# A gated recurrence whose outputs are made already turned: values stationary in blocks of 32 columns

**Profiler page.** How to read it: one execution, slowest core, us unless ns; L and a number is a source line. 1 busy time by engine, 2 the same in 40 slices (tenths; PEclk the granted TensorE clock), 3 DMA queues, 4 the chain that set the end, 5 groups by cost and what they waited for, 6 DMA issues and landing times.

```text
span 551.2 us, 13968 instructions
## 1 busy us (share of the span) xinstructions
PE 530.5 (96%) x5924; PEld 499.7 (91%) x5924; DVE 383.9 (70%) x696; ACT 288.0 (52%) x591; POOL 132.0 (24%) x88
## 2 busy tenths in 40 slices
PE   3999999999999999999999999999999999999997
PEld 1799779998889997899988899999999999999997
DVE  5988888888798777865768778585447645474434
ACT  5767787556875558733568755233234234232311
POOL 2031064065500035200032348212211212022110
PEclk9999999999999999999999999999999999999999
DMA  8967022081210520002600000311021201220032
GB/s 287 329 201 285 1 59 60 2 310 36 60 32 4 200 117 2 2 2 95 253 1 2 1 1 1 80 50 43 1 60 27 87 1 29 59 87 0 2 86 87
DMA packets 24833, 41.96 MB, mean 76 GB/s; under 512 B 3264, under 2 KB 15552, under 8 KB 24384
## 3 DMA queue, kind: packets, MB, share of 16 engines
q1 hardware_dynamic: 24768, 41.04, 23.1%
HBM read 31.46 MB, written 4.72 MB: 66 GB/s over the span
## 4 chain that ended last, share of the span: by engine, by line
PE 83%; ACT 7%; DVE 6%; issue 1%; DMA 1%; SPq 1%
PE bank L1341 18%; PE bank L1343 18%; PE bank L1342 18%; ACT prob L786 5%; PE bank L1359 5%; PE bank L1557 5%; PE bank L1494 4%; PE bank L1442 4%; PE bank L1406 3%; PE bank L1449 3%; PE bank L1429 2%; PE bank L1592 1%; DVE gate L930 1%; DVE nmax L1186 1%; ACT probT L825 1%
## 5 line engine op out<-in xcount | busy, mean ns | idle before, releaser
L1341 PE MATMUL bank<-wt_h,z_h 128*128 128x384 f32 x288 | 97.0, 337 | 0.0
L1343 PE MATMUL bank<-wt_h,z_l 128*128 128x384 f32 x288 | 96.7, 336 | 0.0
L1342 PE MATMUL bank<-wt_l,z_h 128*128 128x384 f32 x288 | 96.4, 335 | 0.0
L786 ACT ACTIVATE prob<-bank,nmax 128x384 f32<-128x384 f32 (+5 forms) x96 | 60.3, 638 | 20.7 <-DVE nmax L1186 20.7
L569 POOL TENSOR_TENSOR trig<-trig,x 128x768 f32<-128x768 f32 x18 | 33.4, 1855 | 142.4 <-ACT trig L681 142.4
L1186 DVE TENSOR_REDUCE nmax<-bank 128x1 f32<-128x384 f32 (+5 forms) x96 | 54.9, 616 | 10.0 <-PE bank L1500 5.3
L1023 DVE TENSOR_SCALAR turns<-bank 128x384 int32<-128x384 f32 x22 | 12.2, 555 | 68.1 <-PE bank L1343 68.1
L1341 PEld LDWEIGHTS bank<-wt_h,z_h 128*128 128x128 f32 x288 | 54.0, 188 | 0.3 <-issue 0.3
L1343 PEld LDWEIGHTS bank<-wt_h,z_l 128*128 128x128 f32 x288 | 54.1, 188 | 0.0
L1342 PEld LDWEIGHTS bank<-wt_l,z_h 128*128 128x128 f32 x288 | 54.0, 187 | 0.0
L1557 PE MATMUL bank<-probT,Vm 128*64 128x128 f32 x672 | 42.0, 276 | 0.7 <-DVE probT L1206 0.2
(11 more groups left out here) (180 smaller groups left out, 1385.2 us busy)
## 6 DMA issues: line engine op xcount, KB each, us to landing
gate<-fT SPq DMA_DIRECT2D x12, 384.0 KB, 3.2
q<-qT SPq DMA_DIRECT2D x12, 384.0 KB, 5.5
k<-kT SPq DMA_DIRECT2D x12, 384.0 KB, 6.1
wt_raw<-w_tok SPq DMA_DIRECT2D x6, 768.0 KB, 9.1
uT<-xb SPq DMA_DIRECT2D x64, 72.0 KB, 2.0
out<-uT SPq DMA_DIRECT2D x24, 192.0 KB, 2.3
V<-v SPq DMA_DIRECT2D x3, 1152.0 KB, 10.7
gate<-fT SPq DMA_DIRECT2D x3, 512.0 KB, 4.9
```

The source lines that it names most:

```text
L786: nc.scalar.activation(prob[:, m % 2, r, at], bank[r][:, at], ACT.Exp, bias=nmax[:, m, k:k + 1], accum_out=den[:, m // 2, which, e:e + 1]) ...
L1341: nc.tensor.matmul(o, a_h, b_h, start=start, stop=False)
L1342: nc.tensor.matmul(o, a_h, b_l, start=False, stop=False)
L1343: return nc.tensor.matmul(o, a_l, b_h, start=False, stop=stop)
```

**Starting point.**

| | us |
|---|---|
| median of 3 runs | 555.48 |
| lowest, highest | 553.83, 558.01 |
| the profiled execution | 552.95 |
| its span | 551.2 |
| TensorE (PE) busy | 530.5 (96%) |
| VectorE (DVE) busy | 383.9 (70%) |
| ScalarE (ACT) busy | 288.0 (52%) |
| GpSimd (POOL) busy | 132.0 (24%) |

**Computes.**

```python
# stage 1: B, H, S, D = 4, 8, 768, 48
f = 1.0 / (1.0 + np.exp(-f_logit))
for t in range(S):
    state = f[:, :, t, :, None] * state + np.einsum('bhd,bhe->bhde', k[:, :, t], v[:, :, t])
    y[:, :, t] = np.einsum('bhd,bhde->bhe', q[:, :, t], state)
x = y.transpose(0, 2, 1, 3).reshape(B, S, H * D)            # (4, 768, 384)
# stage 2: 4 experts of width 64, the best 2 per token
logits = x @ w_gate
for e in range(E):
    q, k, v = x @ wq[e], x @ wk[e], x @ wv[e]
    a = softmax(causal(scale * q @ k.T))
    out += mask_e * w_e * (a @ v @ wo[e])
# stage 3
theta = x @ w_theta                                         # x is now the output of stage 2
u = x + w_tok_r @ (x * cos(theta)) + w_tok_i @ (x * sin(theta))
out = u + relu(u @ w_ch)
```

**Modification.** The operands of the output matmuls are exchanged: 32 columns of `V` or of the state `S` are the weights, and 128 tokens of `Am` or of the queries move past them. The output is then x turned, with channels on the partitions. The 384 channels are 12 blocks of 32; block b is written to quarter b % 4 of the partitions and to column group b // 4. `V` is laid out with 16 zero columns between the two heads of a pair, so that a block which two heads share can be summed in two products. ScalarE copies a chunk's bank twice, as the high part `xT_h` and in full as `xt` (in the first batch the high parts are made from `xt`, later on); VectorE makes `xT_l` from SBUF, after the branch. The transposes of x and their bank ring are gone. In the first batch the low parts of `wvg` go from GpSimd to VectorE, and those of `wqk` are made in four pieces. The step-by-step branch goes through a buffer in DRAM.

```diff
-RING_X, RING_QK, RING_V = NT, 8, NT
+RING_QK, RING_V = 8, NT
+BLOCK = 32
+PAIR_V = 2 * HD + 16
+VW = PAIRS * PAIR_V
+def parts_of(block):
+    p, n = divmod(block, 3)
+    even, odd = p * PAIR_V + n * BLOCK, p * PAIR_V + HD + (n - 1) * BLOCK
+    return [(2 * p, even)] * (n < 2) + [(2 * p + 1, odd)] * (n > 0)
...
# GpSimd, first batch
-            pool.wait_ge(w_hi, 3)
-            pool.wait_ge(judged, 1)
-            lo(wvg_l[:, :, 0:256], wv_raw, wvg_h[:, :, 0:256], wvg_lo)
-            lo(wvg_l[:, :, 256:260], graw[:, :, :], wvg_h[:, :, 256:260], wvg_lo)
+            pool.wait_ge(w_hi, 1)
+            pool.wait_ge(x_lo, NT)
             pool.wait_ge(clamped, gates(1, PAIRS))
-            lo(wqk_l[:, :, :], staged(W_QK, 1536), wqk_h[:, :, :], wqk_lo)
+            for m in (0, 2, 1, 3):
+                at = slice(m * P, (m + 1) * P)
+                lo(wqk_l[:, :, at], staged(W_QK, 1536)[:, :, at], wqk_h[:, :, at], wqk_lo)
...
# ScalarE
+                def made(c):
+                    return ps(out_bank(c))[:, 0:D].rearrange("p (c t) -> p c t", c=NC)
+                def x_high(c):
+                    act.wait_ge(x_copied, upto(it, NT, c + 1))
+                    nc.scalar.copy(xT_h[:, :, tile(c)], xt[:, :, tile(c)]).then_inc(x_hi, 1)
...
                             act.wait_ge(y_done, upto(it, NT, c))
-                            nc.scalar.copy(xn[:, c - 1, :], ps(out_bank(c - 1))[:, 0:D]).then_inc(x_copied, 1)
+                            if it >= 1:
+                                nc.scalar.copy(xT_h[:, :, tile(c - 1)], made(c - 1)).then_inc(x_hi, 1)
+                            nc.scalar.copy(xt[:, :, tile(c - 1)], made(c - 1)).then_inc(x_copied, 1)
...
-                    if n < RING_X:
-                        nc.scalar.copy(xT_h[:, :, n * P:(n + 1) * P],
-                                       ps(ring_bank(it, n))[:, 0:D].rearrange("p (c t) -> p c t", c=NC)).then_inc(ring_hi, 1)
...
# VectorE, behind the branch
+                for n in range(NT):
+                    x_low(n)      # waits for x_hi and x_copied; xT_l = xt - xT_h, x_lo + 1
...
-                for n in range(RING_X):
-                    dve.wait_ge(ring_hi, upto(it, SPLIT, n + 1))
-                    lo(xT_l[:, :, n * P:(n + 1) * P], ps(ring_bank(it, n))[:, 0:D].rearrange("p (c t) -> p c t", c=NC),
-                       xT_h[:, :, n * P:(n + 1) * P], ring_free)
...
# VectorE, first batch, in chunk NT - 2
+                            lo(wvg_l[:, :, 0:256], wv_raw, wvg_h[:, :, 0:256], wvg_lo)
+                            lo(wvg_l[:, :, 256:260], graw[:, :, :], wvg_h[:, :, 256:260], wvg_lo)
...
# TensorE, outputs(c)
-                    for p in range(PAIRS):
-                        for h in (2 * p, 2 * p + 1):
-                            for own in halves_of:
-                                mm = nc.tensor.matmul(ps(out_bank(c))[own, h * HD:(h + 1) * HD],
-                                                      Am[:, c % 2, slot(h) // P, own], V[:, c, h * HD:(h + 1) * HD],
-                                                      start=c == 0 or h % 2 == 0, stop=c == 0, skip_group_check=True)
-                        if c >= 1:
-                            for own in halves_of:
-                                mm = nc.tensor.matmul(ps(out_bank(c))[own, 2 * p * HD:(2 * p + 2) * HD],
-                                                      q[:, p, c * P + own.start:c * P + own.stop],
-                                                      S[:, c % 2, p, :], start=False, stop=True, skip_group_check=True)
+                    products = [[(block, n) for block in range(quarter, D // BLOCK, 4)
+                                 for n in range(len(parts_of(block)) + (c >= 1))] for quarter in range(4)]
+                    for turn in range(max(len(own) for own in products)):
+                        for quarter in range(4):
+                            for block, n in products[quarter][turn:turn + 1]:
+                                p, parts = block // 3, parts_of(block)
+                                dst = ps(out_bank(c))[quarter * BLOCK:(quarter + 1) * BLOCK, block // 4 * P:(block // 4 + 1) * P]
+                                if n < len(parts):
+                                    h, at = parts[n]
+                                    mm = nc.tensor.matmul(dst, V[:, c, at:at + BLOCK], Am[:, c % 2, slot(h) // P, :], start=n == 0,
+                                                          stop=c == 0 and n + 1 == len(parts), skip_group_check=True)
+                                else:
+                                    mm = nc.tensor.matmul(dst, S[:, c % 2, p, block % 3 * BLOCK:(block % 3 + 1) * BLOCK],
+                                                          q[:, p, queries], start=False, stop=True, skip_group_check=True)
...
# TensorE, rings
-                        for c in range(NC):
-                            mm = nc.tensor.transpose(dst[:, c * P:(c + 1) * P], xn[:, n, c * P:(c + 1) * P], ident[:, :])
...
+                        pe.wait_ge(x_lo, upto(it, NT, n + 1))      # before the value product of tile n
```

More of the change, by code:

```diff
@@ L37 @@
 PI_IN = float(np.nextafter(np.float32(np.pi), np.float32(0)))
-RING_X, RING_QK, RING_V = NT, 8, NT
-FIRST_V, FIRST_QK = RING_X, RING_X + RING_V
-RING = RING_X + RING_V + RING_QK
+RING_QK, RING_V = 8, NT
+FIRST_QK = RING_V
+RING = RING_V + RING_QK
 FIRST_JOB = 6
-SPLIT = RING_X + RING_QK
 def qk_of(n):
@@ L56, in ring_bank, with head_at @@
         return n - FIRST_QK
-    return n % 4 if it > B - 2 else (0, 1, 2, 3, 7, 5, 4, 6, 0, 1, 2, 3)[n]
+    return n % 4 if it > B - 2 else (0, 1, 2, 3, 7, 5)[n]
+BLOCK = 32
+PAIR_V = 2 * HD + 16
+VW = PAIRS * PAIR_V
+def head_at(h):
+    return h // 2 * PAIR_V + h % 2 * (HD + 16)
+def parts_of(block):
+    p, n = divmod(block, 3)
+    even, odd = p * PAIR_V + n * BLOCK, p * PAIR_V + HD + (n - 1) * BLOCK
+    return [(2 * p, even)] * (n < 2) + [(2 * p + 1, odd)] * (n > 0)
 TILES = [(NT // 2 - 1 - n, NT // 2 + n) for n in range(NT // 2)]
@@ L240, in build @@
         k = sb("k", [P, PAIRS, T], where=inputs_ctx, side="right")
-        V = sb("V", [P, NT, D], where=inputs_ctx, side="right")
+        V = sb("V", [P, NT, VW], where=inputs_ctx, side="right")
         def s1(name, shape, dt=F32):
@@ L264, in build @@
         recurrence_ctx = ExitStack()
-        xn = sb("xn", [P, NT, D], where=recurrence_ctx)
+        xt = sb("xt", [P, NC, T], where=recurrence_ctx)
         recurrence_ctx.close()
@@ L353, in build @@
         slow_blank, slow_v_in, slow_in, slow_exp = sem("slow_blank"), sem("slow_v_in"), sem("slow_in"), sem("slow_exp")
-        slow_step, slow_turn, slow_pair = sem("slow_step"), sem("slow_turn"), sem("slow_pair")
+        slow_step, slow_pair, slow_back, slow_hi = (sem(n) for n in ("slow_step", "slow_pair", "slow_back", "slow_hi"))
         v_in, v_first = sem("v_in"), sem("v_first")
@@ L366, in build @@
         ring_done, ring_hi, ring_free = sem("ring_done"), sem("ring_hi"), sem("ring_free")
+        x_hi, x_lo = sem("x_hi"), sem("x_lo")
         routed, route_exp = sem("routed"), sem("route_exp")
@@ L636, in step_by_step @@
                         settle(act, ticks)
-                    act.wait_ge(slow_pair, (pair + 1) * 16)
+                    for h in range(2):
+                        act.dma_start(slow_x.rearrange("(p h e) t -> p h e t", h=2, e=HD)[bass.ds(p, 1), h, :, :].rearrange(
+                            "p e t -> (p e) t"), slow_y[64 * h:64 * h + HD, :]).then_inc(slow_pair, 16)
+                    act.wait_ge(slow_pair, (pair + 1) * 32)
                     settle(act, ticks)
+                for c in range(NC):
+                    act.dma_start(xt[:, c, :], slow_x[c * P:(c + 1) * P, :]).then_inc(slow_back, 16)
+                act.wait_ge(slow_back, upto(it, 16 * NC, 16 * NC))
+                settle(act, ticks)
             def hi(dst, src, s):
@@ L720, in _, with tile @@
             for it in range(B):
+                def tile(c):
+                    return slice(c * P, (c + 1) * P)
+                def made(c):
[3 more added lines that the diff above has]
+                    nc.scalar.copy(xT_h[:, :, tile(c)], xt[:, :, tile(c)]).then_inc(x_hi, 1)
                 def recurrence_copies():
@@ L746, in recurrence_copies @@
                                 hi(wvg_h[:, :, 256:260], graw[:, :, :], w_hi)
+                            elif c == NT - 2:
+                                for n in range(NT - 2):
+                                    x_high(n)
                             elif c == NT - 1:
+                                x_high(NT - 2)
                                 exp_gates(1, (0, 1))
@@ L769, in _ @@
                 act.wait_ge(y_done, upto(it, NT, NT))
-                nc.scalar.copy(xn[:, NT - 1, :], ps(out_bank(NT - 1))[:, 0:D]).then_inc(x_copied, 1)
+                nc.scalar.copy(xt[:, :, tile(NT - 1)], made(NT - 1)).then_inc(x_copied, 1)
                 with act.If(is_steep > 0):
                     step_by_step(it)
```

(83 more changed lines are left out.)

12 lines of the change are left out of this document (5 added, 7 removed).

**Forecast.** TensorE, busy 96% of the span and without idle time where the change acts, was taken as the bound: 555.5 - 7.8 + 3 + 2 + 0.5 = 553, put at 552 us as some waiting may be hidden; range 546 to 562.

**Effect.** New time over old: 0.9881, so faster.

| | before | after |
|---|---|---|
| median us | 554.74 (4 runs, 553.83 to 558.01) | 548.62 (4 runs, 548.19 to 549.38) |
| profiled execution, us | 552.95 | 548.19 |
| its span, us | 551.2 | 546.5 |

The ratio of after to before is 0.9881, with a 95% interval of 0.9837 to 0.9924: 1.2% faster. The medians lie 6.1 us apart, the two profiled executions 4.8 and their spans 4.7; before's runs scatter more, and in later series its median was 554.1, 553.9 and 554.1. The traces account for the 4.7. (The table ahead of the change has the 555.48 of three runs; with the fourth the median is 554.74.)

A forecast was written before the change was run, and what follows sets the result against it.

The forecast's parts named there:

- The transposes, 7.8 us: On TensorE ahead of the value products: removing 18 transposes of x per batch, 1.94 us each batch, saves 7.8 us in four.
- The outputs, 3 us more: A chunk's output matmuls on TensorE: 56 records at about 31 ns, 1.75 us instead of 1.61, cost 3 us in all.
- The wait for the first low part, 2 us: Value products wait for VectorE's first low part of x: 0.4 us per batch, somewhat more in the first, 2 us back.
- Later giveback, 0.5 us: VectorE's later chain moves up less than TensorE does, which costs perhaps 0.5 us more.
- The way to slower, 592 us: Output blocks of 32 columns overlap no better than halves: 3.5 us per chunk, kernel near 592 us; slower by over 1%: 0.18.

**Why the prediction was right, and which terms were off.**

The kernel became 1.2% faster (554.7 to 548.6 us, ratio 0.9881) because TensorE, which had no idle time there, no longer turns x: 18 transposes in 1.9 to 2.4 us per batch are gone, the low parts that the next products need are ready when the outputs end, and the outputs in four quarters side by side cost almost nothing more. With only the transposes put back into the changed kernel it took 555.9 us, its span 554.1 instead of 546.5. That is the main cause, shown. The prediction said 552 us, with 546 to 562 as its range, and gave "within 1%" the larger chance (0.5) and "faster by over 1%", which came, 0.32. The mechanism was right; that the number came so near owes something to luck, since two costs were put too high and a third too low.

**The transposes, 7.8 us.** Right: 7.6 us by the spans of the changed kernel with and without them. But the prediction took this gain for certain and the earlier rounding only for what keeps a wait small; it does not say that nearly the whole gain hangs on it. With x rounded only behind the last chunk, as before, and the transposes back, so that only the outputs are exchanged, the kernel took 557.0 us; with only the transposes gone 556.7; with only the rounding early 555.9; with both 548.6. Either half alone gains 1.1 us at most. The old kernel without its transposes took 556.3, longer than with them (554.1): the chain behind the last chunk, a copy, a rounding and a subtraction, held the value products nearly as long as the transposes had. TensorE waited 7.0 us, 3.8 of it in the first batch, and lost, by an estimate from the first batch's value products, about 2.4 us more there to a lower granted clock.

**The outputs, 3 us more.** Mis-sized. The prediction halved the 62 ns of two halves and got 31 ns per record, 0.14 us more per chunk. Measured were 28 ns, 1.56 us per chunk instead of 1.61. What it left out is the step from the state increments, in tiles of 64 columns, to the outputs, in tiles of 32: 0.60 us from start to start, 0.50 before. The Trainium skill, "TensorEngine Tiling (Array Packing)", section Key Properties, says that a change of tiling mode drains TensorE; by that rule a step that was none before now costs, and the 0.1 us agree with it. With four such steps and five shorter outputs a batch pays about 0.15 us, 0.6 us in all, not 3. That the whole 0.1 us is the price of the step is not shown: no run varied it alone, and where the same increments stand ahead of the turning of k, with the same shapes in both kernels, the trace has 0.60 us after against 0.57 before.

**The wait for the first low part, 2 us.** Mostly absent. In the second batch VectorE was past the step-by-step branch early enough to start on the low parts at 109.86, 0.7 us before the first value product at 110.57. TensorE's listed waits for the low parts are 0.4 us, all in the first batch.

**Later giveback, 0.5 us.** Mis-sized the other way: 0.6 us between the value products and the next batch's increments, and a wait of 1.3 us more in the last batch, where VectorE copies value tile 4 out only behind an angle fold. With that fold moved behind the last tile the kernel took 547.3 us. VectorE worked in that order before too; but with the ring of transposed tiles gone, the product that comes next shares a bank with value tile 4 and no longer with tile 2, by the code. Another round of banks was not run.

By the trace of the kernel before, the transposes took 2.1 us in the first batch, 1.9 in the next two and 2.4 in the last, 8.4 in all. Less 0.6 for the outputs and the step, 0.4 for the low part, 0.6 between batches, 1.3 in the last batch, 0.7 for longer stops of TensorE without a named releaser in the first batch (1.4 us in all, 0.7 before) and 0.25 at both ends, about 4.6 us are left; the spans differ by 4.7. The medians differ by 6.1; the 1.4 beyond it are within the scatter of before's runs (553.8 to 558.0).

**The way to slower, 592 us.** Its condition was that blocks of 32 columns overlap no better than halves do. It did not hold: a chunk's 56 instructions took 1.56 us. With the same 56 in an order in which only two quarters work together the kernel took 567.7 us, and with one quarter after the other 617.0. The price was too high as well: within a pair of quarters it is 55 ns and not 62, and records of the next pair begin beside the last of the one before, so a chunk took 2.8 us instead of 3.5.

Left open: what stops TensorE 2.9 us in the first batch when the state increments are 32 instructions a chunk. It stops in the middle of a chunk's outputs, waiting for no semaphore, while inputs still load at 193 GB/s, and the kernel took 549.5 us; with the larger number of instructions only from the second batch on it does not occur, and the kernel takes 546.1 us. That the instructions themselves come late is a guess, not tested.

**What to carry to other kernels.**

Work taken off a saturated engine is worth its time only if what follows it is ready earlier too; find the chain that would hold the next group, and move both in one change, since each alone may gain next to nothing: here 0.2 and 1.1 us alone, 8.3 together. Small output tiles are not dear if neighbours in program order go to different quarters of the array: here 28, 55 or 108 ns per instruction with four, two or one quarter at work, for the same instructions. After such a gain look at the first new wait, and at which banks change their neighbours when a group of tiles goes; here an order of two operations on VectorE gave 1.4 us, and together with state increments in 32 columns from the second batch on the kernel came to 545.0 us, 1.7% below the one before.

**What the runs showed of the hardware.**

- A pause of 1.85 us can lose more than itself. Less than 1 us after TensorE resumed, its granted clock was 0.50 (1.2 GHz) for about 3 us, value products came 0.22 us apart instead of 0.12, and 1.4 us were lost on top. Not each pause did it: two of 2.1 us in the same execution were followed by a full clock, and in the old kernel without transposes a low clock (0.61 from 45 to 50 us) came with the two waits of the first batch but not with those of 1.6 us in the second and third. With 18 useless transposes in each pause all six executions had a mean granted clock of 0.999 or 1.000, without them 0.994 to 0.999; the time was the same (557.0 and 556.7 us) with 8 us more TensorE work.
- TensorE starts instructions for an idle quarter while an earlier quarter still works: at the passage from one quarter to the next four records took 0.22 us, within a quarter 0.43.
- Records of 48 columns in four quarters came at most 11 ns apart, 32 in 0.36 us; 16 in halves took 0.50 us up to the next group in the old kernel. The Trainium skill, "TensorE: Matmul & The Clock Gate", section Back-to-back issue gap, gives an issue floor of about 25 ns for matmuls of up to 64 columns; in packed float32 tiles it is less than half of that per record, and 22 ns for a float32 matmul of two records; the measurement decides.
